# Key tiles of the attention steps from 6 on come by DMA in the scores' layout

**Trace summary.** One profiled execution on the slowest core, in us unless ns is written; L12 is line 12 of the kernel. 1 busy time (PEld: TensorE's weight loads), 2 busy tenths in 40 slices (PEclk: granted clock), 3 DMA queues, 4 the chain that ended last, 5 costly groups with the idle time before them and its releaser, 6 DMA issues. The chain is left out here.

```text
span 475.4 us, 10384 instructions
## 1 busy us (share of the span) xinstructions
PE 449.0 (94%) x3478; PEld 390.7 (82%) x3479; DVE 221.6 (47%) x563; ACT 177.5 (37%) x462; POOL 73.5 (15%) x81
## 2 busy tenths in 40 slices
PE   1789899999999999999999999999999999999992
PEld 1589889998998899899989987788778777777772
DVE  5868854462344434323224665853222222275751
ACT  2786625443333333353222443212222222453540
POOL 0312432230100000000000100211111111111111
PEclk9999999999999999999999999999999999999997
DMA  8998125310310231110025411291111111117200
GB/s 278 344 317 264 63 63 171 111 30 28 119 29 28 65 109 30 56 51 1 1 88 193 185 47 67 74 349 65 44 33 33 36 34 41 39 44 278 117 0 3
DMA packets 20674, 46.70 MB, mean 98 GB/s; under 512 B 3756, under 2 KB 7468, under 8 KB 20640
## 3 DMA queue, kind: packets, MB, share of 16 engines
q1 hardware_dynamic: 18240, 39.99, 24.8%
q0 software_dynamic: 2400, 6.24, 4.1%
HBM read 37.89 MB, written 9.96 MB: 101 GB/s over the span
## 5 line engine op out<-in xcount | busy, mean ns | idle before, releaser
L673 PE MATMUL bank<-x_hi,w_hi 128*128 128x256 f32 x432 | 127.4, 295 | 3.2 <-DVE w_lo L1159 2.6
L673 PE MATMUL bank<-x_hi,w_lo 128*128 128x256 f32 x432 | 122.2, 283 | 0.0
L673 PE MATMUL bank<-x_lo,w_hi 128*128 128x256 f32 x432 | 122.1, 283 | 0.0
L673 PEld LDWEIGHTS bank<-x_hi,w_hi 128*128 128x128 f32 x432 | 82.5, 191 | 6.3 <-DVE w_lo L1159 3.2
L673 PEld LDWEIGHTS bank<-x_lo,w_hi 128*128 128x128 f32 x432 | 82.6, 191 | 0.0
L673 PEld LDWEIGHTS bank<-x_hi,w_lo 128*128 128x128 f32 x432 | 82.5, 191 | 0.0
L1632 POOL TENSOR_TENSOR probs<-probs,rowinv 128x480 f32<-128x480 f32 x24 | 23.7, 987 | 183.5 <-DVE rowinv L1144 183.5
L1361 DVE TENSOR_TENSOR u_lo<-bank,u_hi 128x512 fp32r<-128x512 f32 x28 | 19.3, 691 | 66.1 <-ACT u_hi L1008 66.1
L1012 ACT ACTIVATE up<-bank 128x512 f32<-128x512 f32 x28 | 16.8, 599 | 76.1 <-PE bank L790 57.6
L976 ACT COPY h_a<-bank 128x256 f32<-128x256 f32 x36 | 13.4, 372 | 84.5 <-PE bank L673 84.5
L1673 POOL DMA_INDIRECT rows<-x_rows,index_next x16 | 16.6, 1040 | 182.9 <-DVE index_next L1366 121.2
(11 more groups left out here) (240 smaller groups left out, 787.2 us busy)
## 6 DMA issues: line engine op xcount, KB each, us to landing
e_raw<-experts_dram SPq DMA_DIRECT2D x24, 512.0 KB, 7.8
w_raw<-ffn_w_dram SPq DMA_DIRECT2D x7, 768.0 KB, 12.5
v_w<-v_dram SPq DMA_DIRECT2D x24, 192.0 KB, 2.8
k_all<-k_all_dram SPq DMA_DIRECT2D x8, 400.0 KB, 4.5
q_t<-q_dram SPq DMA_DIRECT2D x24, 128.0 KB, 3.6
x_rows<-y_rows SPq DMA_DIRECT2D x12, 256.0 KB, 2.7
out_dram<-y_rows SPq DMA_DIRECT2D x12, 256.0 KB, 2.7
v_nat<-v_nat_dram SPq DMA_DIRECT2D x3, 512.0 KB, 7.4
```

What stands on the lines that cost most here:

```text
L673: mm = pe.matmul(ring_of(gr, n)[:, 0:GT], w_parts[a][:, f, (w * KD + k) * P:(w * KD + k + 1) * P], x_parts[c][:, gr % XS, k, :], start=i = ...
```

**Old kernel.**

| what | value |
|---|---|
| time, median of 3 runs | 477.01 us (476.43 to 478.77) |
| profiled execution | 477.27 us, span 475.4 us |
| mean granted TensorE clock | 0.995 |
| TensorE matmul busy | 449.0 us (94%) |
| VectorE busy | 221.6 us (47%) |
| ScalarE busy | 177.5 us (37%) |
| TensorE matmul busy, 60 to 75, 75 to 90, 90 to 105, 105 to 120, 120 to 170, 170 to 220 us | all of each stretch |
| DMA share, 30 to 45 / 45 to 60 / 60 to 75 us | 0.94 / 0.25 / 0.16 |
| window copy (L1115), 24 times | 544 / 549 / 798 ns (shortest, median, longest) |
| score matmul (L569), 384 times | 262 / 263 / 458 ns |
| weight loads of L673 waiting for VectorE's `w_lo`, 43 to 220 us | 2.7 us in 2 waits, the longest 1.8 |

**Reference program.**

```python
def _attn_ref(q, k, v):                      # B, H, S, D = 2, 8, 768, 64
    block, window = (32, 16)
    k_sum = k.reshape(B, H, nb, block, D).max(axis=3)
    v_sum = v.reshape(B, H, nb, block, D).mean(axis=3)
    scores_l = scale * np.matmul(q, k.transpose(0, 1, 3, 2))
    mask_l = np.abs(pos[:, None] - pos[None, :]) < window
    scores_s = scale * np.einsum('bhsd,bhnd->bhsn', q, k_sum) + np.log(block)
    scores_all = np.concatenate([np.where(mask_l, scores_l, -1e9), scores_s], axis=-1)
    a = softmax(scores_all)                  # with 1e-9 added to the sum
    return np.matmul(a, np.concatenate([v, v_sum], axis=2))

x = np.maximum(np.maximum(x @ w1, x @ w2), x @ w3) @ w_out     # _moe_ref, 1536 x 512, 768 hidden
# _moe2_ref: rows with x @ w_skip > 0 go to the expert of the largest logit of x @ w_gate,
# h = relu(x @ w1[e]); x + gate * (h @ w2[e]); 8 experts, 1024 hidden
```

**Modification.** From step `BY_LOAD = 6` on, the 96 window keys of each tile are loaded by the sync engine from a new input, laid out on the host as the scores read them; the block maxima are still copied by VectorE.

```diff
+        k_in = [sem(f"k_in{i}") for i in range(KWS)]
...
+        BY_LOAD = PPB + 2
...
+            def load_keys(g):
+                sp.wait_ge(scores_done, g - KWS + 1)
+                sp.dma_start(k_w[:, g % KWS, :, 0:KW], dram["k"][g - BY_LOAD]).then_inc(k_in[g % KWS], 16)
...
             for s in range(PPB, STEPS):
                 if s + PPB < STEPS:
                     load_queries(s + PPB)
+                if s + 2 < STEPS:
+                    load_keys(s + 2)
+                if s + PPB < STEPS:
                     load_values(s + PPB)
...
             def scores(g):
                 pe.wait_ge(k_placed, g + 1)
+                if g >= BY_LOAD:
+                    pe.wait_ge(k_in[g % KWS], 16 * ((g - BY_LOAD) // KWS + 1))
                 pe.wait_ge(q_in[g % QS], 16 * (g // QS + 1))
...
             def place_keys(g):
-                keys = k_all[p % PPB][:, c * QUAD * QT:]
-                windows = bass.AP(tensor=keys.tensor, offset=keys.offset, ap=[keys.ap[0], [QT, QUAD], [1, KW]])
-                dve.tensor_tensor(k_w[:, g % KWS, :, 0:KW], windows, windows, ALU.max)
+                if g < BY_LOAD:
+                    keys = k_all[p % PPB][:, c * QUAD * QT:]
+                    windows = bass.AP(tensor=keys.tensor, offset=keys.offset, ap=[keys.ap[0], [QT, QUAD], [1, KW]])
+                    dve.tensor_tensor(k_w[:, g % KWS, :, 0:KW], windows, windows, ALU.max)
                 dve.wait_ge(ksum_made, p + 1)
                 dve.tensor_copy(k_w[:, g % KWS, :, KW:KC],
                                  ksum[:, p, :].unsqueeze(1).to_broadcast([P, QUAD, NSUM])).then_inc(k_placed, 1)
```

More of the change, by code:

```diff
@@ L1746 @@
     v_steps = by_step(v_windows.swapaxes(1, 2).reshape(PAIRS * QUADS, KW, QUAD, P))
+    k_padded = np.pad(turned[1], pads).reshape(PAIRS, P, KEYS)
+    k_windows = k_padded[:, :, (QT * np.arange(TILES)[:, None] + np.arange(KW)[None, :])]
+    k_windows = k_windows.reshape(PAIRS, P, QUADS, QUAD, KW).swapaxes(1, 2).reshape(PAIRS * QUADS, P, QUAD, KW)
+    k_steps = by_step(k_windows)[PPB + 2:]
     first_w = np.stack([inputs["moe_" + n].reshape(KD, P, KF, P) for n in ("w1", "w2", "w3")])
@@ L1779 @@
     }
-    data = {"q": q_steps, "v": v_steps, "k_all": np.pad(turned[1], pads).reshape(PAIRS, P, KEYS),
+    data = {"q": q_steps, "k": k_steps, "v": v_steps, "k_all": np.pad(turned[1], pads).reshape(PAIRS, P, KEYS),
             "v_all": turned[2].reshape(PAIRS, P, S)[PPB:],
```

**Effect.** The changed kernel takes 488.06 us (median of 4 runs, 486.70 to 488.56) against 477.04 us before, 11.0 us more by the medians. The profiled execution took 486.70 us, the shortest of the four, and has a span of 484.9 us, 9.5 us above the span before.

A forecast was written before the change was run, and what follows sets the result against it. TensorE was taken to bound the kernel, busy throughout 60 to 220 us. 477.0 + 10.5 (stall) - 1 (low-part waits) + 1 (clock) = 487.5 us, range 484.5 to 491.

The forecast's parts named there:

- The load is asked for after it is wanted: Sync engine's key load of step 6: issued at 37.51 us, 3.5 us after TensorE wants it; stall 10.5 us.
- The reason given for the landing: Keys of step 6: transfers issued then took 6.9 to 7.5 us, as the weights fill the DMA engines.
- Issue plus 7 us: Keys of step 6, asked for at about 37.5 us, land 7 us later, at 44.5 us.
- The next keys come in time: Next keys issued near 40 us, wanted 9 us after the resumed scores; later ones have about 10 us.
- Give-back of 1 us: TensorE's waits on the weights' low parts take back about 1 us of the stall, 0.64 at 44.32 us.
- 1 us for the clock: Idle TensorE may restart at a lower clock (longest score matmul 458 ns against 263): 1 us added.
- VectorE's copies are worth 0 to 1 us: VectorE loses 18 copies of 549 ns (9.9 us), behind no long TensorE wait: 0 to 1 us gained.
- Traffic and small pieces: Key loads' pieces of 384 bytes, less than those of any large load, can add up to 1 us.

**Why the prediction of 487.5 us was right.**

The prediction was 487.5 us (range 484.5 to 491), the measured median 488.06. The main cause is shown: TensorE stood still for 9.73 us ahead of the scores of step 6, until the first key load landed behind the weights in the sync engine's queue, and came back at 1.2 GHz for about 3 us. With only that one load in place of VectorE's copy the kernel took 489.21 us; with the loads begun two steps later 476.20; with all 18 loads issued but not waited for 477.51; with the loads of steps 6 and 7 moved ahead of the last weights, all 18 kept, 477.04.

- **The load is asked for after it is wanted: right.** The forecast put its issue at 37.51 us and its landing 7 us later, at 44.5. It was issued at 36.45 and landed 7.2 us later, at 43.65; TensorE had wanted it from 34.0 us. The stall was 9.73 us against 10.5 forecast, which is 0.8 too long because the issue came 1.1 us earlier than in the profile before.
- **The reason given for the landing was only half of it.** "Issue plus 7 us" gave the right number at this one place. It is no rule: issued 9 us earlier by moving seven small loads behind it, the key load took 16.5 us and landed at 43.9 us, and the kernel took 487.95 us. What counts is the bytes ahead of it in the queue, and their rate: moved ahead of another 2.88 MB it landed 9.15 us earlier, which is 315 GB/s. By the landing the DMA engines had moved 13.8 MB since the start of the span in the changed kernel, and 13.7 in the kernel with the one load, where it took them until 46.07 us. The 10.5 us came out well because the profile before had neighbours in the same place of the queue, the queries and values of step 8.
- **"The next keys come in time": true, but only because of the first stall.** Step 7's load was issued at 40.12 us, landed at 46.1 and was used at 54.15. With step 6 put right alone, the scores of step 7 waited 4.37 us for theirs and the kernel took 481.14 us; with the loads begun at step 7 it was 481.33, with a wait of 4.57 us in the profile. Two late loads overlap in one wait; curing one shows the other.
- **Give-back of 1 us: right.** The waits on the weights' low parts fell from 2.7 to 1.5 us, and the step from the scores of 7 to those of 8 was 1.02 us shorter. It is the stall that gives it back: with the copies gone and nothing loaded the waits were still 2.7 us.
- **1 us for the clock: right in kind, small in size.** It cost 1.42 us in this profile (10.42 us between the scores of 6 and 7 instead of 9.00), and 2.66 in that of the kernel with the small tables moved, whose stall had nearly the same length, 9.57 us (44.01 to 55.67 us: 11.66 instead of 9.00).
- **The sum: near by parts that offset each other.** The forecast was 10.5 - 1 + 1 = 10.5 us. The profiled execution has 9.70 (the wait) + 1.42 (the clock) - 1.02 (the give-back) - 0.65 (the expert blocks, of which the forecast had nothing) = 9.45 us, and its time of 486.70 us is 9.4 above that of the profiled one before. The median is 1.4 us longer than that. So the 0.6 us between forecast and median are in part luck. The other three runs were 1.2 to 1.9 us longer than the profiled one. A later landing and a longer stretch at the low clock could each make that: the landing came 2.4 us later in the profile of the kernel with one load. The first of the three, 487.93 us, had a mean granted clock of 0.986 against 0.985 in the profiled one, so a lower clock doesn't account for its 1.2 us; the others had 0.980 and 0.982. These runs have no trace, and the share of each is open.
- **VectorE's copies are worth 0 to 1 us: right for the attention, where it is 0.** Without the copies and without any load, the last score matmul started at 220.0 us against 219.9 (that kernel's end, 496.98 us, belongs to another routing). The 0.3% that the kernel with loads from step 8 gained is not theirs: the kernel before with one more wait on TensorE in each of 18 steps, always satisfied already, copies and all, took 475.82 us and has the same ratio, 0.9971. It comes from the expert blocks, whose pitch fell from 12.57 to about 12.4 us; why added waits do that is open.
- **Traffic and small pieces: right to leave out of the sum.** Issued but unused, the 18 loads gave a ratio to before of 1.0006 (0.9996 to 1.0016). The forecast's "up to 1 us" on the landing for pieces of 384 bytes is not settled: from 60 to 200 us, with the queue nearly empty, the key and the value loads of 192 KB each took, in the changed kernel (count, KB, median us to landing):

```profile
v_w<-v_dram SPq DMA_DIRECT2D x13, 192.0 KB, 2.5
...
k_w<-k_dram SPq DMA_DIRECT2D x13, 192.0 KB, 3.5
```

The key load, in runs of 384 bytes, takes 1.0 us more than the value load, in runs of 2 KB, and nobody waits for it there. But it is issued right behind the queries of 128 KB, and often behind the values too, while the value load finds the queue free; how much of the 1.0 us is the pieces, no run shows. The Trainium skill, page "DMA: Bandwidth & Descriptors", section "Why small descriptors are slow (HBM only)", names a fixed cost per packet; these two rows have the same direction, but don't single it out.

**What to carry to other kernels.**

Before a copy is replaced by a load, find the load's place in the queue and divide the bytes ahead of it by the rate of that stretch (here about 315 GB/s; over the whole start 297 to 316, which moved the landing by 2.4 us); compare that landing with the time the reader wants it, for every load of the start-up, since the first stall hides the next. Freeing an engine that TensorE didn't wait for gained nothing in the attention here, and one late load out of 18 cost all of the 11 us: start the loads a step or two later, or put the first ones ahead of the bulk. A gain of 0.3% needs its own control: here one more wait on TensorE, with nothing else changed, made the same gain.

**What the runs showed of the hardware that was not expected.**

- A stall's price in clock was not in proportion to its length: after 9.73 us of idling the step after it took 1.42 us longer, after 9.57 us 2.66, and after 4.57 us TensorE ran at 1.2 GHz (granted clock 0.50) for 6.1 us, while a wait of 1.42 us left it at 1.00.
- Issuing a load 9 us earlier did not bring its landing forward (43.65 and 43.9 us), though 0.2 MB less stood ahead of it: by then the DMA engines had moved 13.8 and 13.5 MB. With the same bytes ahead, the landing moved by 2.4 us between two kernels as their rate was 316 or 297 GB/s.
- The loop of the expert blocks ran at 12.57 or at about 12.4 us per block with the same work, by whether 16 to 18 more waits stood in TensorE's instructions some 85 us or more ahead of it; in the kernel with nothing but these waits added, all were satisfied already. By which way they act is open.
